# A fused attention, feed-forward and gated-convolution kernel: the first chunk of 512 tokens worked in two halves of 256, and the attention of the chunks shifted against their boundaries

**Profile.** One profiled execution on the slowest core, in us unless ns is written; L12 is line 12 of the kernel. 1 busy time (PEld: TensorE's weight loads), 2 busy tenths in 40 slices (PEclk: granted clock), 3 DMA queues, 4 the chain that ended last, 5 costly groups with the idle time before them and its releaser, 6 DMA issues.

```text
span 1311.8 us, 20615 instructions
## 1 busy us (share of the span) xinstructions
PE 1292.9 (99%) x8460; PEld 1100.9 (84%) x8460; DVE 675.0 (51%) x1012; ACT 384.6 (29%) x621; POOL 68.6 (5%) x73
## 2 busy tenths in 40 slices
PE   6899999999999999999999999999999999999999
PEld 5788888888888888888888888888999999989987
DVE  4654553544544545545445445113956656666661
ACT  3533212212312313213213213114733323333330
POOL 0433000000000000000000000402000000000000
PEclk9999999999999999999999999999999999999999
DMA  9120020110110110110120100311111101101001
GB/s 368 34 73 25 32 72 24 38 66 24 56 48 24 56 48 24 56 60 12 56 72 0 56 24 0 133 64 69 37 35 44 68 24 52 68 16 60 32 17 57
DMA packets 29102, 69.65 MB, mean 53 GB/s; under 512 B 2448, under 2 KB 2448, under 8 KB 28560
## 3 DMA queue, kind: packets, MB, share of 16 engines
q1 hardware_dynamic: 24320, 59.79, 12.9%
q10 hardware_dynamic: 4752, 9.44, 1.8%
HBM read 50.35 MB, written 18.87 MB: 53 GB/s over the span
## 4 chain that ended last, share of the span: by engine, by line
PE 98%; DVE 1%; ACT 0%; DMA 0%; issue 0%; SPq 0%
PE ps L380 31%; PE ps L382 30%; PE ps L381 30%; PE ps L430 2%; PE ps L394 1%; PE ps L420 1%; PE ps L550 1%; DMA k_sb<-in_kk 0%; PE ps L462 0%; PE ps L461 0%; PE ps L476 0%; DVE row_max L813 0%; PE ps L468 0%; ACT x_next L688 0%; DVE prob_first L816 0%
## 5 line engine op out<-in xcount | busy, mean ns | idle before, releaser
L877 DVE SCALAR_TENSOR_TENSOR hl<-ps,hh 128x512 fp32r<-128x512 f32 x144 | 99.5, 691 | 328.5 <-ACT hh L634 328.5
L380 PE MATMUL ps<-xnh,w1h 128*128 128x512 f32 x576 | 228.7, 397 | 0.3 <-issue 0.3
L380 PE MATMUL ps<-hh,w2h 128*128 128x512 f32 x576 | 227.5, 395 | 0.0
L382 PE MATMUL ps<-xnh,w1l 128*128 128x512 f32 x576 | 224.7, 390 | 0.0
L382 PE MATMUL ps<-hh,w2l 128*128 128x512 f32 x576 | 224.6, 390 | 0.0
L381 PE MATMUL ps<-xnl,w1h 128*128 128x512 f32 x576 | 224.5, 390 | 0.0
L381 PE MATMUL ps<-hl,w2h 128*128 128x512 f32 x576 | 224.2, 389 | 0.0
L634 ACT ACTIVATE hh<-ps 128x512 fp32r<-128x512 f32 x144 | 85.5, 594 | 417.2 <-PE ps L382 417.2
L380 PEld LDWEIGHTS ps<-xnh,w1h 128*128 128x128 f32 x576 | 108.1, 188 | 24.3 <-DVE xnl L931 0.4
L382 PEld LDWEIGHTS ps<-hh,w2l 128*128 128x128 f32 x576 | 108.1, 188 | 23.2
L382 PEld LDWEIGHTS ps<-xnh,w1l 128*128 128x128 f32 x576 | 108.1, 188 | 22.8
(11 more groups left out here) (104 smaller groups left out, 1842.9 us busy)
## 6 DMA issues: line engine op xcount, KB each, us to landing
qv_sb<-in_qv SPq DMA_DIRECT2D x34, 512.0 KB, 3.4
x_scratch<-x_cur ACTq DMA_DIRECT2D x9, 1024.0 KB, 4.3
y_raw<-x_scratch SPq DMA_DIRECT2D x8, 1152.0 KB, 5.6
out<-o_sb SPq DMA_DIRECT2D x36, 256.0 KB, 2.0
k_sb<-in_kk SPq DMA_DIRECT2D x34, 256.0 KB, 3.5
w_raw<-in_w SPq DMA_DIRECT2D x8, 1024.0 KB, 14.8
wi_raw<-in_w_in SPq DMA_DIRECT2D x1, 2048.0 KB, 7.5
wo_raw<-in_w_out SPq DMA_DIRECT2D x1, 2048.0 KB, 8.5
```

The costliest lines, as they stand in the source:

```text
L380: nc.tensor.matmul(o, wh, xh, start=first, stop=False)
L382: return nc.tensor.matmul(o, wl, xh, start=False, stop=last)
L877: nc.vector.scalar_tensor_tensor(hl[:, f % RING, :], ps_hid(f), 0.0, hh[:, f % RING, :].bitcast(F32), ALU.max, ALU.subtract).then_inc(hl_d ...
```

**Old kernel.**

| what | value |
|---|---|
| time, median of 3 runs (lowest to highest) | 1314.36 us (1313.01 to 1314.85) |
| span of the profiled execution | 1311.8 us |
| PE busy, weight load busy | 1292.9 us (99%), 1100.9 us (84%) |
| DVE, ACT, POOL busy | 675.0 (51%), 384.6 (29%), 68.6 us (5%) |
| share of PE in the chain that ended last | 98% |
| PE busy in 0 to 20 us, 20 to 40 us, 40 to 60 us | 8.81, 15.83, 19.74 us |
| granted TensorE clock in every stretch | 1.00 of 2.4 GHz |

**Reference program.**

```python
# 8 batches, 8 heads, 576 tokens, head dim 64, float32
scores = scale * np.matmul(q_c, k_c.transpose(0, 1, 2, 4, 3))      # inside blocks of 64 tokens
attn = np.exp(scores - np.max(scores, axis=-1, keepdims=True))
attn = attn / (np.sum(attn, axis=-1, keepdims=True) + 1e-09)
x = np.matmul(attn, v_c)                                           # -> (8, 576, 512)

mu = np.mean(x, axis=-1, keepdims=True)
var = np.mean((x - mu) ** 2, axis=-1, keepdims=True)
xn = (x - mu) / np.sqrt(var + 1e-06) * g_ln
x = x + np.maximum(xn @ w_ch1, 0.0) @ w_ch2                        # 512 -> 2048 -> 512

h = np.maximum(x @ w_in, 0.0)                                      # 512 -> 1024
conv_out = sum(conv_w[t] * hp[:, t:t + S, :] for t in range(3))    # along the tokens, zero-padded
out = (h * (1.0 / (1.0 + np.exp(-conv_out)))) @ w_out              # 1024 -> 512
```

**Patch.** Chunk 0 is worked in two halves of 256 tokens, each through all 16 hidden tiles with products 256 columns wide. Only groups 0 and 1 have their attention and layer norm ahead of the first product. Groups 2 and 3 and their layer norm run beside the first half's products, and so does the first part of chunk 1's attention; the rest of that and chunk 1's layer norm run beside the second half. In the later chunks the scores of a group are always issued interleaved with the values of the group before it, and where that is the last group of a chunk, with the scores of the next chunk's first group, so the separate block of scores at tile 2 is gone; values now stand at tiles 2, 4, 6 and 8 rather than 4, 6, 8 and 10, the copy that keeps x for the residual one tile earlier, and the layer norm's steps one or two tiles earlier. The loads of the first chunk's groups lie where the last quarter of the second weight will be, so that quarter is loaded after group 3's values. The diff, cut to its core:

```diff
@@ -47,13 +47,17 @@
 WARM = 30
-SCORE_AT = {2 * g + 2: g for g in range(GP)}
-TURN_AT = {f + 1: g for f, g in SCORE_AT.items()}
-VALUE_AT = {f + 2: g for f, g in SCORE_AT.items()}
-KEEP_AT = 2
-SUM_AT, MEAN_AT, SQSUM_AT, VAR_AT = 10, 11, 12, 13
+VALUE_AT = {2 * g + 2: g for g in range(GP)}
+TURN_AT = {f - 1: g for f, g in VALUE_AT.items()}
+KEEP_AT = 1
+SUM_AT, MEAN_AT, SQSUM_AT, VAR_AT = 8, 9, 10, 12
 SPLIT_FIRST = 2
+FIRST_VALUES = [{2: (0, 2), 4: (0, 3), 9: (1, 0), 13: (1, 1)}, {1: (1, 2), 5: (1, 3)}]
+FIRST_TURNS = [{f - 1: g for f, g in at.items()} for at in FIRST_VALUES]
+FIRST_KEEP, FIRST_SPLIT = 7, 9
+FIRST_SUM, FIRST_MEAN, FIRST_SQSUM, FIRST_VAR = (4, 6), (5, 7), (6, 9), (7, 11)
...
     def ps_val(c, gl_):
-        n = ACC + gl_ % 2 if isinstance(c, int) and c == 0 else ATT
-        return ps[:, n, :]
+        return ps[:, (ACC, ACC + 3)[gl_] if opening(c, gl_) else ATT, :]
     def ps_turn(c, gl_):
-        n = ACC + 2 if isinstance(c, int) and c == 0 and gl_ % 2 else ATT
-        return ps[:, n, :]
+        return ps[:, HID + 1 if opening(c, gl_) and gl_ else ATT, :]
...
     def ps_score(c, gl_):
-        n = (SCO, HID, HID + 1, ACC + 3)[gl_] if isinstance(c, int) and c == 0 else SCO
+        n = (SCO, HID, ACC + 1, ACC + 2)[gl_] if isinstance(c, int) and c == 0 else SCO
         return ps[:, n, :]
     def prob_at_group(c, gl_):
-        return prob_first if isinstance(c, int) and c == 0 and gl_ % 2 else prob
+        return prob_first[:, gl_ // 2, :] if isinstance(c, int) and c == 0 and gl_ % 2 else prob
+    def after(c, gl_):
+        return (c, gl_ + 1) if gl_ + 1 < GP else (c + 1, 0)
...
+    FH = NT // 2
+    HALVES = (slice(0, FH), slice(FH, NT))
+    def part(c):
+        return HALVES[1] if isinstance(c, int) and c == 0 else slice(0, NT)
+    def hidden_before(j, half=None):
+        return half * FT if half is not None else (j + 1) * FT
+    AHEAD = 2
...
+            load_w1(1)
+            load_w2(1)
             sp.dma_start(g_sb[:, :], g_ln).then_inc(small_in, 16)
             sp.dma_start(cw_sb[:, :, :], conv_w).then_inc(small_in, 16)
-            for n in range(1, FT // PER_LOAD):
+            sp.wait_ge(value_done, 1)
+            load_group(1, 0)
+            for n in range(2, FT // PER_LOAD):
                 load_w1(n)
+                if n == FT // PER_LOAD - 1:
+                    sp.wait_ge(value_done, GP)
                 load_w2(n)
             sp.sem_inc(x2_stored, 16)
             for s in range(OST):
                 sp.sem_inc(o_stored[s], 16)
-            with sp.Fori(1, NC) as c:
+            with sp.Fori(1, NC - 1) as c:
                 for gl_ in range(GP):
-                    load_group(c, gl_)
-            sp.wait_ge(xnl_done, NC * KC)
+                    load_group(*after(c, gl_))
+            for gl_ in range(1, GP):
+                load_group(NC - 1, gl_)
...
                 values_wait(c, gl_)
-                scores_wait(c, gl_ + 1)
+                scores_wait(*after(c, gl_))
                 by_quarters()
                 for p in range(8):
                     value_mm = value_pair(c, gl_, p)
-                    score_mm = score_pair(c, gl_ + 1, p)
+                    score_mm = score_pair(*after(c, gl_), p)
                 value_mm.then_inc(value_done, 1)
...
-                        pe.wait_ge(xnl_done, j * KC + k + 1)
+                        pe.wait_ge(xnl_done, AHEAD if half == 0 else AHEAD + j * KC + k + 1)
                     elif k == 0 and f >= 2:
-                        pe.wait_ge(hl_done, j * FT + f - 1)
-                    mm = split_product(ps_hid(f), w1h[:, f, k * P:(k + 1) * P], w1l[:, f, k * P:(k + 1) * P],
-                                       xnh[:, k, :], xnl[:, k, :], k == 0, k == KC - 1)
+                        pe.wait_ge(hl_done, hidden_before(j, half) + f - 1)
+                    mm = split_product(ps_hid(f)[:, cols], w1h[:, f, k * P:(k + 1) * P], w1l[:, f, k * P:(k + 1) * P],
+                                       xnh[:, k, cols], xnl[:, k, cols], k == 0, k == KC - 1)
                 mm.then_inc(ffn1_done, 1)
...
-            def chunk(j, attend):
+            def chunk(j, attend, score_next=False):
                 for f in range(FT):
-                    if attend:
-                        if f in VALUE_AT and f in SCORE_AT:
+                    if attend and f in VALUE_AT:
+                        if score_next or VALUE_AT[f] + 1 < GP:
                             values_and_scores(j + 1, VALUE_AT[f])
-                        elif f in VALUE_AT:
+                        else:
                             values(j + 1, VALUE_AT[f])
-                        elif f in SCORE_AT:
-                            scores(j + 1, SCORE_AT[f])
                     up(j, f)
                     if attend:
                         if f in TURN_AT:
@@ -518,11 +549,35 @@
                         down(j, f - 2)
                     if attend:
                         if f == MEAN_AT:
-                            feature_mean(j + 1, 1, mean_done)
+                            feature_mean(j + 1, 1, mean_done, score_next)
                         if f == VAR_AT:
-                            feature_mean(j + 1, 2, var_done)
+                            feature_mean(j + 1, 2, var_done, score_next)
                 down(j, FT - 2)
                 down(j, FT - 1)
...
+            def first_chunk(half):
+                for f in range(FT):
+                    if f in FIRST_VALUES[half]:
+                        pair = FIRST_VALUES[half][f]
+                        if pair == (1, 0):
+                            pe.wait_ge(std_done, 1)
+                        if pair == (0, 2):
+                            values(*pair)
+                        else:
+                            values_and_scores(*pair)
+                    up(0, f, half)
+                    if f in FIRST_TURNS[half]:
+                        turn(*FIRST_TURNS[half][f])
+                    if half == 0 and f == 2:
+                        pe.wait_ge(sub_done, GP)
+                    if f >= 2:
+                        down(0, f - 2, half)
+                    if f == FIRST_MEAN[half]:
+                        feature_mean(half, 1, mean_done, True)
+                    if f == FIRST_VAR[half]:
+                        feature_mean(half, 2, var_done, True)
+                down(0, FT - 2, half)
+                down(0, FT - 1, half)
             pe.wait_ge(const_ready, 3)
             scores(0, 0)
@@ -530,27 +585,21 @@
             turn(0, 0)
             scores(0, 2)
             values(0, 0)
+            scores(0, 3)
             turn(0, 1)
-            scores(0, 3)
             first_mean(0)
             values(0, 1)
-            turn(0, 2)
+            first_var(0)
             first_mean(1)
-            first_var(0)
-            values(0, 2)
-            turn(0, 3)
             first_var(1)
-            first_mean(2)
-            values(0, 3)
-            first_var(2)
-            first_mean(3)
-            first_var(3)
             for _ in range(WARM):
                 nc.tensor.matmul(ps[:, ATT, 0:P], ident[:, :], ident[:, :], start=True, stop=True)
-            pe.wait_ge(xnl_done, GP)
-            with pe.Fori(0, NC - 1) as j:
-                chunk(j, True)
+            first_chunk(0)
+            first_chunk(1)
+            with pe.Fori(1, NC - 2) as j:
+                chunk(j, True, True)
+            chunk(NC - 2, True)
             chunk(NC - 1, False)
...
-                    nc.scalar.activation(square[:, k, :], xc[:, k, :], ACT.Square).then_inc(sq_done, 1)
+                    act.wait_ge(xc_done, c * KC + (k + 1))
+                    nc.scalar.activation(square[:, k, cols], xc[:, k, cols], ACT.Square).then_inc(sq_done, 1)
             def std(c):
-                act.wait_ge(var_done, c)
-                nc.scalar.activation(rstd[:, :], ps_mean, ACT.Sqrt, bias=eps[:, 0:1]).then_inc(std_done, 1)
+                cols = part(c)
+                act.wait_ge(var_done, c + 1)
+                nc.scalar.activation(rstd[:, cols], ps_mean[:, cols], ACT.Sqrt, bias=eps[:, 0:1]).then_inc(std_done, 1)
             def split_xn(c):
-                act.wait_ge(ffn1_done, c * FT)
...
+                        exps(*after(*pair))
+                    relu_hi(0, f, half)
+                    if half == 0:
+                        some_his(2)
+                    if f in FIRST_TURNS[half]:
+                        take_turned(*FIRST_TURNS[half][f])
+                    if f == FIRST_SUM[half]:
+                        hi_of_sum(half, 1)
+                    if f == FIRST_MEAN[half]:
+                        squares(half)
+                    if f == FIRST_SQSUM[half]:
+                        hi_of_sum(half, 2)
+                    if f == FIRST_VAR[half]:
+                        std(half)
+                    if half == 0 and f == FIRST_KEEP:
+                        keep_x(0)
+                    if half == 0 and f == FIRST_SPLIT:
+                        split_xn(0)
```

(215 more changed lines are left out.)

33 lines of the change are left out of this document (17 added, 16 removed).

**Forecast.** The prediction took PE as the bound, hardly waiting after the first product; gains come only before that product or from PE work removed. Start -13, chunk 0 +11, later chunks -8 gave -10 to -12 us: 1303 us, range 1296 to 1311.

**Effect.** Change in run time: +2.8%.

The changed kernel took 1351.31 us (median of 4 runs, 1349.28 to 1352.07) against 1314.61 us before (median of 4): a ratio of 1.028, 95% interval 1.0265 to 1.0294. It is slower by 36.7 us.

A forecast was written before the change was run, and what follows sets the result against it.

The forecast's parts named there:

- The step that failed: Later chunks: seven each lose a separate block of scores, some 1.2 us, about 8 us gained; no waits or clock loss counted.
- First product at 35 us, a gain of 13 us: Start: with only two groups ahead of it, the first product comes at 35 us instead of 47.86, about 13 us gained.
- Narrower products at 0.12 us, 5 us more in chunk 0: Chunk 0: 768 products of 256 columns, about 0.12 us each, replace 384 full ones and add about 5 us.
- Values, turns and sums of the two late groups, 3 us: Chunk 0: values and turns of groups 2 and 3, formerly hidden, and the second layer norm's sums add about 3 us.
- 3 us for waits in chunk 0: Chunk 0: 3 us allowed for waits, as half-width tiles last some 2.9 us while DVE and ACT serve softmax and hidden tiles.
- VectorE and ScalarE falling behind in the first half: Rival, chunk 0: 4 rather than 2.9 us for each of 16 tiles, 18 us lost, about 1321 us; chance of slower 0.09.
- 8 us gained from the dropped blocks of scores: From chunk 1 on: seven chunks each lose one block of scores with its change-over, some 1.2 us, about 8 us gained.
- the forecast time: Whole kernel: 1303 us predicted, with a range of 1296 to 1311 us.
- -13 + 11 - 8: Whole kernel: start gains 13 us, chunk 0 costs 11, later chunks gain 8; sum about -10 to -12 us.

**Why the prediction was wrong.**

**The main cause.** The forecast let each of the seven later chunks gain 1.2 us; from chunk 1 on the kernel lost 21.8 us, 3.1 a chunk (4.4 lost, 1.3 gained), because PE had nothing between a transpose and the product that needs its result. The step that failed put PE's waits and the loss of clock in these chunks at nothing. The change put the first turn of a chunk at tile 1 and its values at tile 2. Tiles 0 and 1 have no down-product, so PE's next work after the turn was the values, which wait for ScalarE to copy the turned probabilities out of PSUM, and ScalarE had a copy of 1.89 us ahead of that one. PE waited 2.7 us a chunk, and the products behind the wait ran at the lower clock level (granted clock 0.50), another 1.7 us. With turns, values and the layer norm's steps one tile later in these chunks, and nothing else touched, the kernel took 1319.0 us instead of 1351.3, and from chunk 1 on PE's idle time fell by 18.8 us and its busy time, for the same matmuls, by 12.0. Two more runs part the causes: with only ScalarE's two copies swapped the wait was 0.9 us, no half rate followed, and the kernel took 1325.5 us; with eleven unused products in the wait, the values no earlier, the full rate stayed and it took 1337.1 us.

**The second cause.** Chunk 0 went from 96.6 to 125.7 us. PE waited 15.9 us in it, 4.6 us more went to half-rate products, 5.1 to the narrower products, and the 3.6 us that are left fit the attention and layer norm moved into it. GpSimd splits the weights during this chunk, and VectorE's operations on two SBUF inputs took as long as GpSimd's beside them: four subtractions of 256 columns took 5.7 us, and 1.4 us when GpSimd's subtractions were left out. Without these the whole change took 1335.7 us, chunk 0 111.3 us, and PE's waits in it were 6.1 us; 1.7 of the 9.8 us that went had been PE waiting for a low weight itself. The Trainium skill, page "SBUF — State Buffer", section "SBUF: two separate sides", says that of a VectorE operation with two SBUF inputs and a GpSimd operation that reads SBUF, the one that starts first holds a shared port pair for its whole length and the other waits. The trace has this pattern, four operations 1.4 us apart beside GpSimd operations of 1.44 us.

Point by point:

- *First product at 35 us, a gain of 13 us*: right in number; it began at 35.21 us, a gain of 12.65, and fewer groups ahead of it were the reason. The forecast gave no sum for the 35, and the nearness is in part luck: the two groups' data was there at 32.1 us, and PE was still at warm-up matmuls that ran partly at half rate (8.9 us instead of 6.9).
- *Narrower products at 0.12 us, 5 us more in chunk 0*: right; they begin 0.12 us apart, and 768 of these against 384 at 0.2267 (twelve in the 2.72 us from 443.38 to 446.10 us before) are 5.1 us.
- *Values, turns and sums of the two late groups, 3 us*: in keeping with the 3.6 us that the other entries of chunk 0 leave (29.2 - 5.1 - 15.9 - 4.6), which was not measured by itself.
- *3 us for waits in chunk 0*: this term was mis-sized. It was 15.9 us of waits and 4.6 us of half rate. The forecast allowed the 3 us because VectorE and ScalarE serve softmax and hidden tiles within the 2.9 us of a half-width tile, without a sum; GpSimd's subtractions, 26 of 1.3 us in this chunk of the kernel before, had no place in it. The prediction named VectorE and ScalarE falling behind in the first half as its way to a slower kernel, at 18 us; VectorE did fall behind and the size was near, but 9.8 of the 15.9 us of waits and the half rate went when GpSimd's subtractions were left out.
- *8 us gained from the dropped blocks of scores*: the gain was there, for with turns and values one tile later the stretch from chunk 1 to the end took 1158.4 us against 1167.4 before. The step that failed is that this was taken to be all that happens in a later chunk: the wait and the half rate cost 30.8 us there. The shift of turn and values from tiles 3 and 4 to tiles 1 and 2 was read as a change of numbers; before, a down-product of some 2.7 us lay between the two and covered ScalarE's copy.
- *The clock*: the forecast had no term for it, since the granted clock was 1.00 in every stretch before, the start with its waits, one of 3.3 us, included. From its first product to 1270 us PE never waited in that kernel, so its trace could not show what one would cost there beyond its length.

Taken together: without the wait behind the turn the kernel is 0.4% slower than before, and without GpSimd's subtractions as well it took 1305.6 us, 0.6% faster and within 3 us of the forecast time (the forecast's own terms, -13 + 11 - 8, give 1304 rather than 1303). That nearness is partly luck: the start gained 15.7 us in that kernel, not 13, and chunk 0 was 15.7 us longer, not 11. In the changed kernel the start and the dropped blocks bring some 22 us, and the longer chunk 0 takes 29 us away. The kernel of 1305.6 us leaves out the low parts of two weights, so it shows the size of the cause and is no kernel to use.

**What to carry to other kernels.**

When a pipeline is shifted by one stage, look at what stands in the matmul engine's list between a product and the next product that needs its result by way of another engine: this gap, with the other engine's list ahead of the hand-over, decides, and a stage at the edge of a loop may have less in it than the stages inside. Where a wait of the matmul engine is likely, count the slower products behind it too; here 2.7 us of waiting cost 4.4 us, while 0.9 us at the same place cost no more than itself. And before work of VectorE is moved to where GpSimd is busy, lay the two timelines over each other.

**What the runs showed of the hardware that was not expected.**

- After a wait of 2.71 us the granted clock fell to 0.50 (1.2 of 2.4 GHz) with PE at work again: the values begin at 269.23 us, and the products from 270.80 us on run at half rate, 0.42 us apart, before they return to 0.23. After a wait of 0.91 us it did not fall. The length alone does not decide: in the start of the kernel before, a wait of 3.27 us (up to 13.20 us) left it at 1.00. Eleven unused products in the wait kept the clock at full rate and made the kernel 14.3 us faster. The Trainium skill, page "TensorE: Matmul & The Clock Gate", section "What's actually happening", says that the gate follows how busy the array has been recently; the filled wait agrees with it.
- A VectorE operation of eight columns on one SBUF input was held up by GpSimd too: adding a constant to the row sums took 0.79 us at 81.05 us beside a GpSimd subtraction, and 0.17 us without it. These two rows, of the changed kernel and of the one without GpSimd's subtractions:

```profile
81.05 0.79 DVE L893 TENSOR_SCALAR row_sum<-row_sum 128x8 f32<-128x8 f32 x1
```

```profile
73.87 0.17 DVE L896 TENSOR_SCALAR row_sum<-row_sum 128x8 f32<-128x8 f32 x1
```
